# Order of weight loads, low-part splits and the first spread product at the start of a dense gated stage

## The chip, the cores and the metric

One Trainium2 chip, one of its cores. The metric is the device time of one execution in microseconds, the median of the runs shown. "Clock" is the clock that the chip grants TensorE, as a share of full speed; it has two levels, 1.2 and 2.4 GHz (0.50 and 1.00 in the rows).

## The reference, cut to what matters

Three stages follow each other. Attention with a hash mask gives x (1536 tokens of 512). A mixture of 8 experts routes every token to one expert. The last stage, which the change touches, is a gated dense network over all tokens:

```python
def _moe2_ref(x, w_gate, w_val, w_out, rms_g):          # x (1536, 512), d_ff 1536
    rms = np.sqrt(np.mean(x * x, axis=-1, keepdims=True) + 1e-06)
    xn = x / rms * rms_g
    g = xn @ w_gate
    silu = g * (1.0 / (1.0 + np.exp(-g)))
    val = xn @ w_val
    return (silu * val @ w_out).astype(np.float32)
```

## The kernel before, in words

**Number format.** Every fp32 operand of a large product is split in two bf16 parts, a high one (the upper half of the fp32 word, read in place for weights) and a low one (the rest). A product is three bf16 matmuls: high by high, high by low, low by high. For weights GpSimd computes the low parts: split(k) for the experts (L1353), split_group(n) for a group of dense weights (L1360, four instructions), split_out(f) for one of 12 blocks of the output weights wo (L1379).

**Experts.** Ten blocks (8 experts and 2 for what overflows), each with a hidden and an output product. Their 20 weight items of 2 MB pass through four ring slots. VectorE and ACT move results out of PSUM into hT and y (high part by ACT, low part by VectorE).

**Dense stage, loads.** w_gate and w_val are cut into four groups of 384 columns (WGROUPS). load_group(n) issues two DMAs of 768 KB (L447) into ring slot n, once slot_free says that the last expert item in that slot is used up: for group 0 output block 7, for group 1 the last hidden block, for groups 2 and 3 the last two output blocks. The output weights wo (3072 KB, L536) lie where xT was and wait for staged, the last copy out of xT. All of these are issued by SyncE on one queue, in program order; before, that order is group 0, wo, groups 1, 2, 3.

**Dense stage, scaling and splitting.** ACT multiplies a group by rms_g (scale_group, L935, four instructions); group 0 ahead of the copies of the last y block, group 1 behind them, groups 2 and 3 in the steps 2 and 5 (SPLIT_AT). GpSimd splits each group behind its scaling, in the order: the 20 expert items, split_group(0), split_group(1), a wait for wo and y, OUT_AHEAD = 3 times split_out, a wait for the three diagonals (diag_ready), then the steps. In step n it computes the low part of s (s_lo, L1399), then split_out(n + OUT_AHEAD) while there are blocks left, and in steps 2 and 5 split_group(2) and (3).

**Dense stage, norms.** TensorE computes the Gram blocks y'y of the tokens, 128 at a time, in three rounds of 512 (token_norms, L771 to L773). VectorE takes the diagonals (L1260, L1261), then for all 12 x 128 tokens together a chain of short operations on 12 elements per partition: L1263 to L1265 give the mean, ACT the square root (L953), L1267 to L1272 reciprocal, one Newton step and the gate. L1274 writes three fp32 diagonal matrices, one per round, each of which raises diag_ready. spread(c) on TensorE (L781) multiplies a matrix of ones by diagonal c: the factors of 512 tokens, in every partition. ACT copies them to inv_at (take_spread, L959).

**Dense stage, steps.** There are 36 steps, three rounds of 12 blocks of d_ff. gate_and_value(n) runs two halves of 12 matmuls (L796 to L798): the gate half (a = 0) raises gate_half, the value half (a = 1) raises gv_ready. VectorE: gp = gate x inv_at (L1281); ACT: the sigmoid (L979); VectorE: silu (L1283) and sv = value x silu (L1289), which raises sv_ready; ACT: s_hi (through the helper at L851); GpSimd: s_lo. PSUM banks of the steps alternate, so gate_and_value(n) waits for sv(n - 2). project(n) (L804 to L806, 12 matmuls) accumulates over d_ff and follows gate_and_value(n + 2); it waits for wo_lo of its block and for s_lo(n), and project(0) also for all three inv_at.

**TensorE's order**, written out by hand: the last expert output, the token norms, gate_and_value(0), spread(0), gate_and_value(1), spread(1), spread(2), then for n = 2 to 35 gate_and_value(n) and project(n - 2), and the last projections.

Of the kernel before, what the change touches and what calls it, by code (L numbers as in the profile page):

```python
# [43 lines left out]
ROUNDS = NTOK // GROUP  # L44
# [5 lines left out]
GC = GF * P  # L50
GWORDS = 2 * KD * GC
SPLIT_AT = [2, 5]
OUT_AHEAD = 3

PENALTY = 2.0 ** 20
NO_MATCH = -2.0 ** 18
# [87 lines left out]
def build(nc, qk, v, proj, w_router, w1, w2, w_gate, w_val, w_out, rms_g, consts, out):  # L144
# [11 lines left out]
    def sem(name):  # L156
        return ctx.enter_context(nc.semaphore(name))

    with ctx:
# [127 lines left out]
        def bank(i):  # L287
            return psum[:, i, :]
# [80 lines left out]
        diag_ready = sem("diag_ready")  # L369
# [19 lines left out]
        def _(sp):  # L389
# [54 lines left out]
            def load_group(n):  # L444
                k = 2 * BLOCKS + n
                for a, w in enumerate((w_gate, w_val)):
                    sp.dma_start(group_of(ring[k % RING])[:, a, :, :],  # L447
                                 w[:, n * GC:(n + 1) * GC].rearrange("(j p) f -> p j f", p=P))\
                        .then_inc(w_loaded[k % RING], 16)

            def slot_free(k):

                for u in range(BLOCKS):
                    if item_of_hidden(u) == k - RING:
                        sp.wait_ge(h_ready, KF * (u + 1))
                    if item_of_output(u) == k - RING:
                        sp.wait_ge(y_ready, KD * (u + 1))
# [72 lines left out]
            for n in range(WGROUPS):  # L530
                slot_free(2 * BLOCKS + n)
                load_group(n)
                if n == 0:

                    sp.wait_ge(staged, BLOCKS - 1)
                    sp.dma_start(wo[:, :, :], w_out.rearrange("(j p) n -> p j n", p=P)).then_inc(wo_loaded, 16)  # L536
# [6 lines left out]
        def _(pe):  # L543
# [152 lines left out]
            for u in range(BLOCKS):  # L696
                n = pe.value_load(table[0:1, T_COUNT + u:T_COUNT + u + 1], min_val=1, max_val=WMAX)
# [80 lines left out]
            def spread(c):  # L778

                pe.wait_ge(diag_ready, c + 1)  # L780
                mm(bank(SPREAD_BANK[c]), ones32[:, :], gram[c].rearrange("p t c -> p (t c)"), start=True, stop=True)\  # L781
                    .then_inc(spread_ready, 1)

            def gate_and_value(n):
                c, f = n // KF2, n % KF2
                g, cols = f // GF, slice((f % GF) * P, (f % GF + 1) * P)
                if c == 0 and f % GF == 0:
                    pe.wait_ge(w_split, 2 * BLOCKS + g + 1)
                if n >= 2:

                    pe.wait_ge(sv_ready, n - 1)
                for a in range(2):
                    o = bank(2 * (n % 2) + a)
                    for j in range(KD):
                        yh, yl = y_hi[:, j, c * GROUP:(c + 1) * GROUP], y_lo[:, j, c * GROUP:(c + 1) * GROUP]
                        mm(o, w_up[g][:, a, j, cols], yh, start=(j == 0), stop=False)  # L796
                        mm(o, w_up[g][:, a, j, cols], yl, start=False, stop=False)  # L797
                        last = mm(o, w_low[g][:, a, j, cols], yh, start=False, stop=(j == KD - 1))  # L798
                    last.then_inc(gv_ready if a else gate_half, 1)

            def project_tile(n, t):
                c, f = n // KF2, n % KF2
                hh, hl = s_hi[n % 3][:, t * P:(t + 1) * P], s_lo[n % 3][:, t * P:(t + 1) * P]
                mm(bank(4 + t), hh, wo_up[:, f, :, 1], start=(f == 0), stop=False)  # L804
                mm(bank(4 + t), hl, wo_up[:, f, :, 1], start=False, stop=False)  # L805
                mm(bank(4 + t), hh, wo_lo[:, f, :], start=False, stop=(f == KF2 - 1))\  # L806
                    .then_inc(finished if n == STEPS - 1 else projected, 1)
# [15 lines left out]
            for c in range(ROUNDS):  # L823
                token_norms(c)
            gate_and_value(0)
            spread(0)
            gate_and_value(1)
            spread(1)
            spread(2)
            for n in range(2, STEPS):  # L830
                gate_and_value(n)
                if n < STEPS - 1:
                    project(n - 2)
# [459 lines left out]
        def _(pool):  # L1293
# [83 lines left out]
            def split_out(f):  # L1377

                G.tensor_tensor(wo_lo[:, f, :], wo[:, f, :], wo_up[:, f, :, 1], ALU.subtract).then_inc(wo_split, 1)  # L1379
# [2 lines left out]
            split_group(1)  # L1382
            pool.wait_ge(wo_loaded, 16)
            pool.wait_ge(y_ready, KD * (BLOCKS - 1))
            for f in range(OUT_AHEAD):
                split_out(f)
            pool.wait_ge(diag_ready, ROUNDS)

            pool.wait_ge(gate_in, 16)

# [6 lines left out]
            for n in range(STEPS):  # L1397
                pool.wait_ge(shi_ready, n + 1)
                G.tensor_tensor(s_lo[n % 3][:, :], sv[n % 2][:, :], s_hi[n % 3][:, :], ALU.subtract).then_inc(slo_ready, 1)  # L1399
                if n + OUT_AHEAD < KF2:  # L1400
                    split_out(n + OUT_AHEAD)
                if n in SPLIT_AT:
# [29 lines left out]
```

## Time and profile before

| | us |
|---|---|
| median of 3 runs | 724.87 (724.82 to 725.48) |
| profiled execution, its own time | 726.79 |
| profiled execution, span | 725.0 |
| TensorE busy in the span | 649.1 |
| GpSimd busy | 406.1 |
| VectorE busy | 374.0 |
| ACT busy | 293.4 |

The profile is of one execution. Its time line counts from the first instruction; all stretches and starts below are in us on that line. The dense stage takes from the token norms, shortly before 420 us, to the end. A row of a time line gives start, duration, engine, source line, output and inputs, how many instructions stand in the row, and in brackets how long the engine had been idle and what released it. Matmuls overlap: the duration of one in a row is longer than the distance from start to start.

### The profile page before, as it was taken

To read this page: it belongs to the slowest core of one execution; us is meant where nothing else is said; L and a number is where in the kernel's file an instruction comes from. 1 tells how busy PE (TensorE), PEld (TensorE's weight loads), DVE (VectorE), ACT (ScalarE), POOL (GpSimd) and SP (SyncE) were. 2 spreads that over 40 slices of the span, in tenths; PEclk is the share of its full clock that TensorE was granted. 3 is DMA by queue.
4 is the path that set the end of the run, shared out by engine and by line. 5 is a ranking of instruction groups with operands and counts; after the bars stand their busy time and mean duration, and the time that the engine had idled before them with its cause. 6 is when DMAs were issued, how large, how long until landed. Compare 5 with 4: busy or idle time off the path is not lost.

```text
span 725.0 us, 14952 instructions
## 1 busy us (share of the span) xinstructions
PE 649.1 (90%) x6334; PEld 420.9 (58%) x6370; DVE 374.0 (52%) x655; ACT 293.4 (40%) x496; POOL 406.1 (56%) x246
## 2 busy tenths in 40 slices
PE   3799999999996059999999798999999999999997
PEld 1256666666675059999998773444444444444442
DVE  6778888988873636444456555323222222322221
ACT  1355655655563006666668833331121111121112
POOL 5377777876876499788979963662122111141112
PEclk9999999999999569999999679999999999999999
DMA  6886495674593373786678990000001000010001
GB/s 183 225 213 123 129 218 105 158 189 102 120 353 152 117 234 121 261 292 242 250 258 303 341 321 1 0 1 1 0 7 54 0 1 1 0 59 1 0 1 58
DMA packets 48626, 94.13 MB, mean 130 GB/s; under 512 B 18000, under 2 KB 22224, under 8 KB 47536
## 3 DMA queue, kind: packets, MB, share of 16 engines
q1 hardware_dynamic: 46640, 86.87, 40.0%
q0 software_dynamic: 1920, 6.31, 2.3%
q8 instruction: 50, 0.82, 0.5%
q14 instruction: 16, 0.13, 0.1%
HBM read 79.88 MB, written 6.30 MB: 119 GB/s over the span
## 4 chain that ended last, share of the span: by engine, by line
PE 75%; DVE 14%; DMA 3%; issue 2%; ACT 2%; POOL 2%; SPq 1%; POOLq 0%; DVEq 0%; ACTq 0%
PE psum L797 8%; PE psum L796 8%; PE psum L798 8%; PE psum L804 4%; PE psum L805 4%; PE psum L806 4%; PE psum L579 3%; PE psum L748 3%; PE psum L749 3%; PE psum L747 3%; PE psum L728 3%; PE psum L729 3%; PE psum L730 3%; DVE psum L1063 2%; PE psum L593 2%
## 5 line engine op out<-in xcount | busy, mean ns | idle before, releaser
L1399 POOL TENSOR_TENSOR s_lo<-sv,s_hi 128x512 bf16<-128x512 f32 x36 | 41.6, 1156 | 204.7 <-ACT s_hi L851 204.5
L1324 POOL TENSOR_TENSOR probs_lo<-probs 128x768 bf16<-128x768 f32 x80 | 118.6, 1491 | 60.6 <-ACT probs L889 60.4
L1353 POOL TENSOR_TENSOR low<-ring 128x4096 bf16<-128x4096 f32 x20 | 140.0, 7015 | 17.8 <-DMA ring<-in_moe_w 17.8
L889 ACT ACTIVATE probs<-psum 128x384 f32<-128x384 f32 x192 | 92.6, 490 | 71.9 <-PE psum L594 69.2
L797 PE MATMUL psum<-y,ring 128*128 128x512 bf16 x284 | 108.1, 381 | 0.4
L798 PE MATMUL psum<-y,low 128*128 128x512 bf16 x282 | 107.1, 380 | 0.2
L796 PE MATMUL psum<-y,ring 128*128 128x512 bf16 x280 | 106.6, 381 | 0.3
L1281 DVE TENSOR_TENSOR gp<-psum,inv_at 128x512 f32<-128x512 f32 x36 | 24.9, 692 | 151.2 <-PE psum L798 149.7
L1063 DVE TENSOR_REDUCE psum<-psum 128x1 f32<-128x768 f32 x96 | 88.5, 960 | 15.8 <-PE psum L579 15.2
L979 ACT ACTIVATE sig<-gp 128x512 f32<-128x512 f32 x36 | 22.7, 630 | 140.2 <-DVE gp L1281 140.2
L613 PE MATMUL psum<-value,probs 128*128 128x73 bf16 x576 | 69.1, 199 | 2.8 <-POOL probs_lo L1324 2.1
L747 PE MATMUL psum<-hT,ring 128*128 128x0 bf16 x320 | 68.2, 233 | 3.0 <-POOL low L1353 3.0
L908 ACT ACTIVATE hT<-psum 128x512 bf16<-128x512 f32 x80 | 46.8, 599 | 58.8 <-PE psum L730 58.5
L614 PE MATMUL psum<-value_lo,probs 128*128 128x72 bf16 x576 | 69.0, 195 | 0.0
L615 PE MATMUL psum<-value,probs_lo 128*128 128x73 bf16 x576 | 69.0, 197 | 0.0
L748 PE MATMUL psum<-hT,ring 128*128 128x0 bf16 x320 | 68.2, 233 | 0.0
L749 PE MATMUL psum<-hT,low 128*128 128x0 bf16 x320 | 68.1, 233 | 0.0
L593 PE MATMUL psum<-head 128*128 128x384 bf16 x192 | 64.4, 336 | 1.1 <-ACT head L851 0.5
L1232 DVE SCALAR_TENSOR_TENSOR hT<-psum,hT 128x512 bf16<-128x512 f32 x80 | 53.7, 689 | 19.5 <-ACT hT L908 18.3
L594 PE MATMUL psum<-head 128*128 128x384 bf16 x192 | 63.6, 331 | 0.0
L728 PE MATMUL psum<-window,ring 128*128 128x0 bf16 x288 | 59.8, 228 | 4.3 <-DVE hT L1232 2.1
L613 PEld LDWEIGHTS psum<-value,probs 128*128 128x128 bf16 x576 | 56.0, 97 | 10.6 <-POOL probs_lo L1324 2.9
(196 smaller groups left out, 1477.2 us busy)
## 6 DMA issues: line engine op xcount, KB each, us to landing
ring<-in_moe_w SPq DMA_DIRECT2D x20, 2048.0 KB, 8.6
pair_in<-in_qk SPq DMA_DIRECT2D x8, 1152.0 KB, 5.5
head<-in_qk SPq DMA_DIRECT2D x16, 384.0 KB
head<-in_qk SPq DMA_DIRECT2D x32, 192.0 KB, 5.3
head<-pair_in SPq DMA_DIRECT2D x32, 192.0 KB, 3.6
rows_in<-sorted_x SPq DMA_DIRECT2D x12, 257.0 KB, 4.6
value<-in_v SPq DMA_DIRECT2D x16, 192.0 KB, 5.8
ring<-in_moe_w_gate SPq DMA_DIRECT2D x4, 768.0 KB, 11.3
```

The costliest lines, as they stand in the source:

```text
L613: mm(o, p_hi, value_up[b][:, kt, :], start=(kt == 0), stop=False)
L728: mm(o, w_hi, xh, start=(j == 0), stop=False)
L747: mm(o, w_hi, hh, start=(f == 0), stop=False)
L748: mm(o, w_hi, hl, start=False, stop=False)
L749: last = mm(o, w_lo, hh, start=False, stop=(f == KF - 1))
L796: mm(o, w_up[g][:, a, j, cols], yh, start=(j == 0), stop=False)
L797: mm(o, w_up[g][:, a, j, cols], yl, start=False, stop=False)
L798: last = mm(o, w_low[g][:, a, j, cols], yh, start=False, stop=(j == KD - 1))
L889: nc.scalar.activation(probs[h % 2][:, t, half * HALF:(half + 1) * HALF], bank(ST_BANK + n % 2)[:, 0:HALF], ACT.Exp, scale=SCALE).then_inc ...
L1063: V.reduce_max(row_max[:, t // 2, t % 2:t % 2 + 1], psum[:, first:first + 2, 0:HALF], AX.XY).then_inc(s_free, 1)
L1324: G.tensor_tensor(probs_lo[par][:, t, :], probs[par][:, t, :], probs_up[par][:, t, :], ALU.subtract)\
L1353: G.tensor_tensor(low[k % RING][:, :], ring[k % RING][:, :], upper[k % RING][:, :, 1], ALU.subtract)\
```

## The change

Three edits. SyncE issues the output weights behind group 1 instead of behind group 0. GpSimd waits for the three diagonals before its first split_out instead of after, and does two ahead of the steps instead of three, so that the split_out of block n + 2 (was n + 3) stands in step n. TensorE issues spread(0) between the gate half and the value half of step 1 instead of between steps 0 and 1.

```diff
--- before.py
+++ after.py
@@ -50,7 +50,7 @@
 GC = GF * P
 GWORDS = 2 * KD * GC
 SPLIT_AT = [2, 5]
-OUT_AHEAD = 3
+OUT_AHEAD = 2
 
 PENALTY = 2.0 ** 20
 NO_MATCH = -2.0 ** 18
@@ -530,7 +530,7 @@
             for n in range(WGROUPS):
                 slot_free(2 * BLOCKS + n)
                 load_group(n)
-                if n == 0:
+                if n == 1:
 
                     sp.wait_ge(staged, BLOCKS - 1)
                     sp.dma_start(wo[:, :, :], w_out.rearrange("(j p) n -> p j n", p=P)).then_inc(wo_loaded, 16)
@@ -797,6 +797,8 @@
                         mm(o, w_up[g][:, a, j, cols], yl, start=False, stop=False)
                         last = mm(o, w_low[g][:, a, j, cols], yh, start=False, stop=(j == KD - 1))
                     last.then_inc(gv_ready if a else gate_half, 1)
+                    if n == 1 and a == 0:
+                        spread(0)
 
             def project_tile(n, t):
                 c, f = n // KF2, n % KF2
@@ -823,7 +825,6 @@
             for c in range(ROUNDS):
                 token_norms(c)
             gate_and_value(0)
-            spread(0)
             gate_and_value(1)
             spread(1)
             spread(2)
@@ -1382,9 +1383,9 @@
             split_group(1)
             pool.wait_ge(wo_loaded, 16)
             pool.wait_ge(y_ready, KD * (BLOCKS - 1))
+            pool.wait_ge(diag_ready, ROUNDS)
             for f in range(OUT_AHEAD):
                 split_out(f)
-            pool.wait_ge(diag_ready, ROUNDS)
 
             pool.wait_ge(gate_in, 16)
```

## Rows read from the trace of the kernel before

**Rows 1.** The page: GB/s moved by DMA, in 40 slices of 18.1 us.

```profile
GB/s 183 225 213 123 129 218 105 158 189 102 120 353 152 117 234 121 261 292 242 250 258 303 341 321 1 0 1 1 0 7 54 0 1 1 0 59 1 0 1 58
```

**Rows 2.** Busy time by stretch: length, PE, PEld, DVE, ACT, POOL, clock, DMA share, GB/s.

```profile
436.00:438.00 2.00, 0.12 (x1) 0.12 (x2) 1.86 (x6) 0.25 (x2) 0.46 (x1) 1.00 0.00 0
438.00:440.00 2.00, 2.00 (x4) 0.58 (x5) 1.03 (x2) 0.28 (x1) 0.00 (x0) 0.55 0.00 0
...
460.00:480.00 20.00, 19.94 (x92) 8.91 (x92) 6.17 (x8) 5.34 (x8) 9.07 (x8) 1.00 0.00 1
```

**Rows 3.** Time line of TensorE, 430 to 448 us.

```profile
430.19 0.38 PE L797 MATMUL psum<-y,ring 128*128 128x512 bf16 x1
...
434.93 0.38 PE L798 MATMUL psum<-y,low 128*128 128x512 bf16 x1
437.88 1.80 PE L781 MATMUL psum<-ring,ones 128*128 128x512 f32 x2 [2.57 <-DVE ring L1274]
439.48 0.63 PE L796 MATMUL psum<-y,ring 128*128 128x512 bf16 x1
...
445.72 1.88 PE L781 MATMUL psum<-ring,ones 128*128 128x512 f32 x4
447.65 0.38 PE L797 MATMUL psum<-y,ring 128*128 128x512 bf16 x1
```

**Rows 4.** Time line of VectorE (DVE), 431 to 443 us.

```profile
431.69 0.38 DVE L1263 TENSOR_TENSOR ssq<-ssq,gi 128x12 f32<-128x12 f32 x1
432.10 1.39 DVE L1264 TENSOR_TENSOR ssq<-ssq,gi 128x12 f32<-128x12 f32 x1
433.53 0.96 DVE L1265 TENSOR_SCALAR mean<-ssq 128x12 f32<-128x12 f32 x1
...
435.52 0.96 DVE L1269 TENSOR_TENSOR root<-root,inv 128x12 f32<-128x12 f32 x1
...
436.73 0.17 DVE L1271 TENSOR_TENSOR inv<-root,inv 128x12 f32<-128x12 f32 x1
...
437.14 1.90 DVE L1274 TENSOR_TENSOR ring<-cst,inv 128x512 f32<-128x512 f32 x3
...
442.54 0.69 DVE L1289 TENSOR_TENSOR sv<-psum,silu 128x512 f32<-128x512 f32 x1
```

**Rows 5.** GpSimd (POOL): its time line, and the page's group of s_lo.

```profile
415.09 5.74 POOL L1360 TENSOR_TENSOR low<-ring 128x768 bf16<-128x768 f32 x4
427.72 5.75 POOL L1360 TENSOR_TENSOR low<-ring 128x768 bf16<-128x768 f32 x4 [6.88 <-ACT ring L935]
433.42 3.04 POOL L1379 TENSOR_TENSOR wo_lo<-wo 128x512 bf16<-128x512 f32 x3
...
L1399 POOL TENSOR_TENSOR s_lo<-sv,s_hi 128x512 bf16<-128x512 f32 x36 | 41.6, 1156 | 204.7 <-ACT s_hi L851 204.5
```

**Rows 6.** DMA issues (SyncE); landings of wo, then of group 0's halves.

```profile
405.56 1.20 SPq L447 DMA_DIRECT2D ring<-in_moe_w_val  x1
406.80 0.51 SPq L536 DMA_DIRECT2D wo<-in_moe_w_out  x1
409.65 3.10 SPq L447 DMA_DIRECT2D ring<-in_moe_w_gate  x1
412.79 3.49 SPq L447 DMA_DIRECT2D ring<-in_moe_w_val  x1
...
DMA to landing us min/median/max: 15.7/15.7/15.7
...
DMA to landing us min/median/max: 5.1/6.2/7.2
```

**Rows 7.** Time line of ACT, 416 to 435 us.

```profile
416.20 2.43 ACT L851 ACTIVATE y<-psum 128x512 f32 x4
426.71 3.42 ACT L935 ACTIVATE ring<-ring,gain 128x768 f32<-128x768 f32 x4 [8.07 <-DMA ring<-in_moe_w_val]
...
434.53 0.21 ACT L953 ACTIVATE root<-mean 128x12 f32<-128x12 f32 x1 [3.10 <-DVE mean L1265]
```

## The prediction

> **What bounds the kernel now.** I read the page's slices first (40 of 18.1 us). What the DMAs move falls from 321 GB/s in slice 24 to 1 in the next: at 435 us the weights are in [rows 1]. The change touches the stage that begins about there, so I took stretches next. From 460 us on TensorE is busy 19.94 of 20 us at clock 1.00 [rows 2]: a microsecond won ahead of that is won at the end, and making another engine faster behind it wins nothing. The hole is just ahead: in 436 to 438 us TensorE is busy 0.12 of 2 us, and in the 2 us after it is full, but at 0.55, a mixture with mostly its lower level (1.2 of 2.4 GHz) [rows 2].
>
> **The hole on TensorE's own time line** [rows 3]. Step 0 runs from its second matmul, L797 at 430.19, to its 24th, L798 at 434.93. That is 22 places, 0.2155 us each, so its slot ends at 435.15. Then nothing until the first spread product, L781 at 437.88, which was released by the first diagonal (VectorE, L1274): 2.73 us. That spread takes 1.60 us until L796 at 439.48, and the 24 matmuls of step 1 take 6.24 us until 445.72, where 24 x 0.2155 = 5.17 is their price at the upper level. Spreads 1 and 2 follow; L797 stands at 447.65, and one place is taken off for the L796 ahead of it, which has no record: step 2 starts at 447.43, the two spreads took 1.71, 0.86 each at the upper level. From 435.15 to 447.43 that makes 2.73 + 1.60 + 6.24 + 1.71 = 12.28 us. Of these 2.73 are waiting, and (1.60 - 0.86) + (6.24 - 5.17) = 1.81 are the lower clock that came with it.
>
> **Why the diagonal is late** [rows 4, 5]. VectorE's chain on 12 elements starts at 431.69. An undisturbed link takes 0.17 us, 0.21 from start to start (as at 436.73). L1264 takes 1.39, L1265 0.96, L1269 0.96, and L1263 0.38. GpSimd runs split_group(1) until 427.72 + 5.75 = 433.47, then three split_out from 433.42 to 436.46, so about 434.43, 435.45 and 436.46 are their ends. L1264 ends at 433.49, L1265 at 434.49, L1269 at 436.48, each within 0.06 us of the end of a GpSimd instruction: they were held until it was through.
> The page "SBUF — State Buffer" of the Trainium skill, section "SBUF: two separate sides", says so in general: a VectorE operation with two SBUF inputs, or in a two-port mode, and a GpSimd operation take a shared pair of ports as an exclusive lock, for a whole instruction. The trace agrees, by those ends. By that rule all of the excess leaves once GpSimd is quiet; if the cause were another, the diagonal would stay where it is, and the gain below would be 0.15 us smaller.
>
> **Part 1: group 1 ahead of the output weights.** No bytes and no DMAs are added; one of 3072 KB moves behind two of 768 KB on SP's queue. Now wo is issued at 406.80 and lands 15.7 us later, at 422.5; the halves of group 1 are issued at 409.65 and 412.79 [rows 6], and the second releases ACT's scaling at 426.71 [rows 7], 13.9 us later. They can't be issued sooner, because SP waits there for the last hidden block to leave the slot. But they will have only group 0 ahead of them. Bounds for the landing: from the halves of group 0, which took 5.1 and 7.2 us [rows 6], to 13.9, no gain. I take 7, at the near end, since that queue was as short: 417 to 418 us. ACT is free at 418.6 (y's last four copies start at 416.20 and take 2.43 [rows 7]) and scales until 422; GpSimd ends split_group(0) at 415.09 + 5.74 = 420.83 [rows 5] and splits group 1 until about 426.6. That lies beside the token norms on TensorE and is free there. Were the cover gone, a piece of it (5.75 / 4 = 1.4 us) could hold one of VectorE's gram operations; the last gram, which sets the chain's start, isn't out of TensorE before 429.97, when step 0 begins. The price is that wo lands later: 1.5 MB at the 341 GB/s of slice 23 [rows 1] is 4.6 us, so about 427. For it waits split_out(0) on GpSimd, and for that project(0), which stands behind step 2, at 447.43 + 5.17 = 452.6 now. SP gets no new wait (staged is long reached), groups 2 and 3 keep their order, and the bytes end at 435 as now, where the earlier of the two is wanted by ACT some 14 us later.
>
> **Part 2: split_out behind the third diagonal, two ahead instead of three.** It takes 3.04 us of GpSimd out of VectorE's chain, and part 1 takes split_group(1) out of it. The chain without delays: three links from 431.69, 432.32; the root on ACT 0.21 [rows 7] and some 0.07 for the two hand-overs, 432.60; the reciprocal, taken as a link, and five links, 1.26; the first diagonal with its hand-over 437.88 - 437.14 = 0.74. Sum 434.6, against 437.88 now. All three diagonals take 1.90, so they stand at 435.8, and the two split_out run to 437.9 with nobody waiting. Behind the added wait on GpSimd are these two, gate_in (which VectorE used at 431.69 already) and the stream of s_lo, whose first waits for s_hi(0), after 442. One split_out (1.0 us) is added to the steps, in the tenth. GpSimd idles 204.7 us ahead of its 36 s_lo, 5.7 a step [rows 5], so it is hidden; steps 2 and 5, with split_group besides, carry what they did.
>
> **Part 3: spread(0) between the halves of step 1.** No instruction is added. TensorE goes on from step 0: 435.15 + 12 x 0.2155 = 437.73. The diagonal is there at 434.6, or at 437.88 at worst: a wait of 0 or 0.15. Spread 0.86 (438.59), second half 2.59 (441.18), spreads 1 and 2 1.71 (442.89). Step 2 starts at 442.89 instead of 447.43, **4.54 us earlier**. Two roads lead there: with parts 1 and 2 alone, the diagonal at 434.6 would be ahead of 435.15 as well. So I expect part 3 alone to bring nearly all, parts 1 and 2 alone too, and all together no more than either.
>
> **What is late next.** Step 2 needs sv(0). Now that ends at 442.54 + 0.69 = 443.23 [rows 4], 3.75 us behind the spread's slot (439.48). After: 438.59 + 3.75 = 442.34, 0.55 us ahead of 442.89: the thinnest margin of the plan. If a split_out (1.0 us) held silu(0), TensorE would wait 0.5 us; with the diagonals on time GpSimd is idle then. project(0), after at 448.06, needs three spreads copied and s_lo(0) (1.16 us behind s_hi(0), at about 444.2) and has 3 us to spare.
>
> **Sum.** The profiled execution has a span of 725.0 and a time of 726.79. Minus 4.54: 720.46 and 722.25. It lies 1.9 us over the median of 724.87, from which I start: 724.87 - 4.5 = 720.4. Unknown: the diagonal 0 to 0.15, sv(0) 0 to 0.5, a second change between data types on TensorE 0 to 0.2 (a quarter of a spread), and the 0.66 us by which the three times differ; together 719.6 to 721.3.
>
> **Rivals.** A measurement of this kernel can tell 0.2%, 1.45 us, from no change.
> - **The clock falls anyway (0.07).** If the spread's fp32 passes take it down, and not the idle time, only the 2.73 is won and 1.81 stays: 722.1. Against it: around the two spreads at 445.72 nothing falls; L797 at 447.65 takes 0.38 us as at 430.19, where L796 at 439.48 took 0.63 [rows 3]. The page "TensorE: Matmul & The Clock Gate" of the Trainium skill, section "Part 1: The HAM clock gate", has the clock set by how busy the array has been recently, which would keep it up here; the trace agrees so far.
> - **The gain is eaten ahead of the stage (0.05).** Up to 430 us TensorE waits on ACT and GpSimd in turns. ACT's copies of the last y stand right behind the scaling of group 0, whose second half landed at 405.56 + 7.2 = 412.8 [rows 6], just when ACT came free for it. Group 0 later by 3 us is 3 us at the end: 723.4. Against it: after the change fewer bytes are under way beside group 0, not more.
> - **The output weights come late: slower (0.03).** wo stands behind group 1, and if the queue isn't served in order, behind groups 2 and 3. split_out(0) waits for wo, project(0) for split_out(0). It costs from the point where wo lands after 448.06 - 1.0 = 447.0, and outweighs the gain from 451.6 on. Landing at 455, it gives 724.87 + 3.4 = 728.3. Against it: no bytes move after 435 [rows 1].
> - **Parts 1 and 2 do not what they say (0.05, same time).** Group 1 lands as late as now, split_group(1) holds L1264 until 433.5, and the first diagonal follows at 435.9, still ahead of 437.73: 720.4 to 720.7.
> - **The forecast (0.80).**
>
> The range 719.4 to 722.2 holds the forecast with its unknowns, the fourth rival and the first; the others and the tails stay out. Faster by over 0.2% (under 723.4): 0.92, within 0.2% 0.05, slower 0.03.
>
> **What would show it.** In the changed kernel no wait at L781; granted clock 1.00 from 430 us to the end; L1264, L1265 and L1269 at 0.17 us; split_group(1) at about 421 us and split_out behind the third diagonal; step 2 starts 4.5 us earlier, and what follows moves with it. Wrong would be a wait of TensorE for sv, a low clock after the spread, project(0) waiting for wo_lo, or a step 0 that starts at another time than 429.97.

## The result, and the profile after

| | before | after |
|---|---|---|
| median of 13 runs, us | 725.67 (724.82 to 728.78) | 723.12 (721.32 to 725.15) |
| ratio | | 0.996, 95% interval 0.9945 to 0.9975 |
| profiled execution, span | 725.0 | 721.4 |
| profiled execution, its own time | 726.79 | 723.22 |

The change makes the kernel faster by 0.4%, which is 2.9 us by the ratio; its interval runs from 1.8 to 4.0 us. Forecast were 4.5 us. So the direction was right and the size was not, and 723.12 lies above the range of 719.4 to 722.2.

The time line of TensorE in the changed kernel, one fence from step 0 to step 2, answers [rows 3]:

```profile
431.14 0.38 PE L797 MATMUL psum<-y,ring 128*128 128x512 bf16 x1
...
438.48 0.38 PE L798 MATMUL psum<-y,low 128*128 128x512 bf16 x1
438.69 1.02 PE L781 MATMUL psum<-ring,ones 128*128 128x512 f32 x2
439.55 0.38 PE L796 MATMUL psum<-y,ring 128*128 128x512 bf16 x1
...
442.14 1.88 PE L781 MATMUL psum<-ring,ones 128*128 128x512 f32 x4
444.07 0.38 PE L797 MATMUL psum<-y,ring 128*128 128x512 bf16 x1
```

No bracket stands behind L781: it waits for nothing, and all matmuls around it take 0.38 us. Step 0 starts one place ahead of the first row, at 430.92, and step 2 one place ahead of the last, at 443.86. VectorE's chain answers [rows 4]:

```profile
432.64 0.17 DVE L1264 TENSOR_TENSOR ssq<-ssq,gi 128x12 f32<-128x12 f32 x1
432.85 0.17 DVE L1265 TENSOR_TENSOR ssq<-ssq,gi 128x12 f32<-128x12 f32 x1
433.05 0.17 DVE L1266 TENSOR_SCALAR mean<-ssq 128x12 f32<-128x12 f32 x1
...
433.97 0.17 DVE L1270 TENSOR_TENSOR root<-root,inv 128x12 f32<-128x12 f32 x1
...
434.79 1.90 DVE L1275 TENSOR_TENSOR ring<-cst,inv 128x512 f32<-128x512 f32 x3
...
442.56 0.69 DVE L1290 TENSOR_TENSOR sv<-psum,silu 128x512 f32<-128x512 f32 x1
```

(From VectorE's part on, line numbers are one higher than before.) Every short operation now takes 0.17 us. GpSimd shows why, against [rows 5]:

```profile
415.05 11.43 POOL L1361 TENSOR_TENSOR low<-ring 128x768 bf16<-128x768 f32 x8
436.86 2.04 POOL L1380 TENSOR_TENSOR wo_lo<-wo 128x512 bf16<-128x512 f32 x2 [10.38 <-DVE ring L1275]
```

Groups 0 and 1 are split in one go until 426.5, then GpSimd is quiet for 10.38 us, in which the whole chain fits.

Three segments will describe a trace of this kernel: **A**, start to step 0; **B**, step 0 to step 2; **C**, step 2 to the end. Before: A 429.97, B 17.46, C 277.57. After: A 430.92, B 12.94, C 277.54. B lost 4.52 us, where the sum said 4.54. C moved with TensorE. A took 0.95 us back. Was that the change's doing, or was the sum made from an execution that isn't typical? The experiments ask that first. "Theory 1" and "theory 2" below are these two answers: A scatters by itself, or the change makes A longer.

### The profile page after: what moved, and what is told of

It is laid out like the page before. It is cut to its first block, busy times and chain, and to the rows that moved or that the text cites. A ratio compares the mean times of both kernels' runs of the same rounds, so it can differ in the third digit from the quotient of the medians.

```text
span 721.4 us, 14952 instructions
## 1 busy us (share of the span) xinstructions
PE 650.0 (90%) x6334; PEld 421.5 (58%) x6370; DVE 371.1 (51%) x655; ACT 292.7 (41%) x496; POOL 406.3 (56%) x246
## 4 chain that ended last, share of the span: by engine, by line
PE 77%; DVE 13%; issue 3%; DMA 3%; ACT 2%; POOL 2%; SPq 1%; POOLq 0%; DVEq 0%; ACTq 0%
PE psum L797 9%; PE psum L798 9%; PE psum L796 9%; PE psum L806 4%; PE psum L807 4%; PE psum L808 4%; PE psum L579 3%; PE psum L747 3%; PE psum L749 3%; PE psum L748 3%; PE psum L728 3%; PE psum L730 3%; PE psum L729 3%; PE psum L593 3%; PE psum L594 2%
## 5 line engine op out<-in xcount | busy, mean ns | idle before, releaser
L1354 POOL TENSOR_TENSOR low<-ring 128x4096 bf16<-128x4096 f32 x20 | 139.9, 7014 | 17.7 <-DMA ring<-in_moe_w 17.6
L747 PE MATMUL psum<-hT,ring 128*128 128x0 bf16 x320 | 69.0, 235 | 2.2 <-POOL low L1354 2.2
L748 PE MATMUL psum<-hT,ring 128*128 128x0 bf16 x320 | 68.9, 235 | 0.0
```

Source lines behind the costliest of these rows:

```text
L747: mm(o, w_hi, hh, start=(f == 0), stop=False)
L748: mm(o, w_hi, hl, start=False, stop=False)
L1354: G.tensor_tensor(low[k % RING][:, :], ring[k % RING][:, :], upper[k % RING][:, :, 1], ALU.subtract)\
```

## The experiments

Every kernel here, other than the three single traces of the kernel before, was timed beside the kernel before on the same chip, and its ratio is to those runs. The kernels were not all on one chip, so a difference between two of them is safer by their ratios than by their times. "Mean" is over the runs of that kernel.

### The two kernels again

**The changed kernel a second time.** No edit.

> The changed kernel a second time. Three segments are read in every trace: A, start to step 0 of the dense stage (429.97 us before, 430.92 after); B, step 0 to step 2 (17.46 before, 12.94 after); C, step 2 to the end (277.57 and 277.54). Theory 1 (the change is worth 4.5 us in B, and what is missing at the end is A scattering from run to run for reasons that have nothing to do with the change): B is 12.9 again, A somewhere between 428 and 432, the median 3.5 to 4.5 us under before. Theory 2 (the change itself makes A longer by 1 to 2 us, through the transfers or GpSimd): A again 431 or more, the median 2 to 3 us under before.

**The kernel before a second time.** No edit.

> The kernel before a second time, for its own scatter. Theory 1: B 17.2 to 17.6, A differs from 429.97 by as much as A of the changed kernel does from one trace to another (0.5 us or more), and the place where A differs is one where the granted clock differs. Theory 2: A is 430.0 within 0.3.

Measured: the changed kernel 722.76 median of 12 (721.27 to 724.59), ratio 0.996 again (0.9944 to 0.9977), against 725.55 for 35 runs of the kernel before (723.0 to 729.59). A 428.99, B 12.93, C 277.58. So A isn't 431 or more, and in this trace it is below the 429.97 of before, which speaks against theory 2; the next two experiments speak against it too. The median, 2.8 us under before, missed the 3.5 to 4.5 of theory 1. The kernel before gave 725.96 (12 runs, 723.16 to 729.13) and the surprise, in B. Its time line of TensorE:

```profile
433.88 0.38 PE L798 MATMUL psum<-y,low 128*128 128x512 bf16 x1
435.95 1.12 PE L781 MATMUL psum<-ring,ones 128*128 128x512 f32 x2 [1.69 <-DVE ring L1274]
436.91 0.38 PE L796 MATMUL psum<-y,ring 128*128 128x512 bf16 x1
```

The wait is 1.86 us from the end of step 0's last slot (2.73 in the first trace), the matmul behind the spread takes 0.38 us instead of 0.63, and the granted clock is 1.00 in every stretch from 426 us on. B is 14.89. That trace of the same program is 2.57 us better in B than the one I had summed over. Theory 1 expected 17.2 to 17.6 here: it missed too. The scatter isn't only in A.

### One part at a time

**Part 3 alone.**

```diff
+                    if n == 1 and a == 0:
+                        spread(0)
...
             gate_and_value(0)
-            spread(0)
```

> Part 3 alone: spread(0) between the halves of step 1, loads and split_out as before. Prediction: the diagonal still comes late, 7.9 us after the start of step 0, against 7.76 for the first half of step 1: a wait of up to 0.2 us, clock stays at the upper level, B = 13.0 to 13.3, gain 4.2 to 4.5 us. By theory 1 its time equals that of the whole change within 0.5 us. By theory 2 it has A as before and is 1 to 2 us faster than the whole change.

Measured: 722.79 (720.96 to 725.66), ratio 0.9958 (0.994 to 0.9976), the same as the whole change. B 12.93. Its chain on VectorE is as hindered as before (L1265 and L1266 0.96 and 0.97 us), and its first diagonal is started at 437.96, 6.17 us behind step 0; it doesn't matter, since L781 has its place only at 439.56, and no wait is listed for it. With the hand-over of 0.74 the diagonal was there 6.9 us behind step 0, where 7.9 had been expected and with it a B of 13.0 to 13.3: the same hindered chain is a microsecond shorter here than in the first trace. A is 431.79, the longest of all versions with a part of the change, though this one moves no transfer and no GpSimd work: theory 2 had asked for an A as before and a time 1 to 2 us under the whole change.

**Parts 1 and 2 alone.**

```diff
-                if n == 0:
+                if n == 1:
...
+            pool.wait_ge(diag_ready, ROUNDS)
             for f in range(OUT_AHEAD):
                 split_out(f)
-            pool.wait_ge(diag_ready, ROUNDS)
```

(with OUT_AHEAD = 2)

> Parts 1 and 2 alone: group 1 ahead of wo, split_out behind the diagonals, spread(0) between steps 0 and 1 as before. The chain without delays brings the first diagonal 4.6 us after the start of step 0, ahead of the 5.17 of the step: no wait, B = 12.9 to 13.1, time that of the whole change. By theory 2 it carries the whole loss in A (431 or more). If the diagonal is late after all, a wait of 0.1 to 1 us shows at L781 and B is longer by that.

Measured: 722.81 (722.4 to 723.51), ratio 0.9968 (0.9951 to 0.9984), B 12.93, A 430.18. Either road leads to the same place, and the loss that theory 2 put into the transfers (A of 431 or more) isn't there.

**Part 1 alone.**

```diff
-                if n == 0:
+                if n == 1:
 
                     sp.wait_ge(staged, BLOCKS - 1)
```

> Part 1 alone: group 1 ahead of wo, three split_out as soon as wo has landed (about 427), so 427 to 430 us, ahead of VectorE's chain at 431 to 432. If that holds the chain is free, B = 12.93 and the time that of the whole change: part 2 is worth nothing. If wo lands at 429 or later, the split_out meet the chain and B is 13 to 15.

Measured: 723.06 (721.51 to 724.15), ratio 0.9966 (0.9951 to 0.9981), B 12.93. GpSimd:

```profile
416.60 11.44 POOL L1360 TENSOR_TENSOR low<-ring 128x768 bf16<-128x768 f32 x8
428.00 3.04 POOL L1379 TENSOR_TENSOR wo_lo<-wo 128x512 bf16<-128x512 f32 x3
```

The three split_out end at 431.04; the chain starts at 433.24. The order in which SyncE issues its DMAs is enough, by itself, to clear VectorE's way in this trace.

**Part 2 alone.**

```diff
+            pool.wait_ge(diag_ready, ROUNDS)
             for f in range(OUT_AHEAD):
                 split_out(f)
-            pool.wait_ge(diag_ready, ROUNDS)
```

(with OUT_AHEAD = 2)

> Part 2 alone: split_out behind the diagonals, group 1 behind wo as before. split_group(1) still holds VectorE's chain until it ends, 2.4 to 3.5 us after the start of step 0, then the chain runs free: first diagonal 5.5 to 6 us after the start of step 0, wait 0.3 to 0.9 us, no low clock, B = 13.2 to 13.9. Mean 0.3 to 0.9 us over the whole change's.

Measured: 723.86 (721.63 to 725.85), ratio 0.9972 (0.9954 to 0.9991), B 13.75. GpSimd, then VectorE:

```profile
427.99 5.74 POOL L1360 TENSOR_TENSOR low<-ring 128x768 bf16<-128x768 f32 x4 [6.46 <-ACT ring L935]
```

```profile
432.31 1.44 DVE L1263 TENSOR_TENSOR ssq<-ssq,gi 128x12 f32<-128x12 f32 x1
433.79 0.17 DVE L1264 TENSOR_TENSOR ssq<-ssq,gi 128x12 f32<-128x12 f32 x1
```

L1263 is held until 433.75, where split_group(1) ends (433.73), and all links behind it are short. That is the delay taken apart: one holder is left, and one link pays. B is 0.82 over the undisturbed 12.93 (a wait of 0.72 from the end of the slot), and the mean is 723.84 against 722.91 for the changed kernel on its second set of runs, another chip: 0.9 us, the upper end of what was expected. By the ratios it is 0.9 us as well (0.9972 against 0.996), and their intervals overlap, so the time alone doesn't show the difference; B does, in one trace.

### The wait, filled with work

The kernel before, with matmuls that nothing reads in the place where TensorE waits; its output isn't touched by them.

```diff
             gate_and_value(0)
+            for _ in range(10):
+                mm(bank(7), ones[:, :], y_hi[:, 0, 0:GROUP], start=True, stop=True)
             spread(0)
```

> The kernel before with ten extra 128x512 matmuls (bank 7, overwritten at once) between step 0 and spread(0): TensorE works where it waited, 10 x 0.2155 = 2.16 us. It computes nothing more than that. Theory 1b (the kernel before waits in every execution, but the clock falls after the wait only in some): B = 12.93 plus the wait, at least 2.16, so 15.1 to 15.7, in every execution; no clock below 1.00 from 430 us on; the mean 0.3 to 1.0 us under before. Theory 1c (the clock falls in nearly all executions and the trace of before is typical): mean 1.8 us under before. If filling buys nothing at all, the low clock is not the waiting's doing.

Measured: 725.84 median (723.81 to 727.27), ratio 1.0004 (0.9988 to 1.002); mean 725.82, against 725.58 for 29 runs of the kernel before. B 15.15, clock 1.00 from 428 us on, no wait at L781. In this trace the diagonal was started at 438.55, so it was there at about 439.3, 2.1 us behind step 0's last slot (437.18): the extra matmuls fill a wait that was there, and the clock stays up. TensorE works 2.16 us more and loses nothing that can be measured. So the wait of the kernel before and what the clock costs with it come to about 2 us on average (0.8 to 3.1 by the interval of the ratio), if A is alike in both. Theory 1c, 1.8 us under before, is out. The 0.3 to 1.0 us that 1b expected did not show; the interval reaches down to 0.9 us, so they aren't excluded either. What did change is the spread: the slowest of the 12 runs took 727.27, where the 29 of the kernel before reach 729.22.

### Three more traces of the kernel before

> The kernel before, a third trace. Open: how long TensorE waits for the first diagonal in it (2.73 us and 1.86 us so far) and whether the clock falls after the wait (yes, no). From the ten extra matmuls, which cost nothing on average: in most executions a wait of 1.7 to 2.2 us without a fall, B 14.8 to 15.2; a fall only beside a longer wait.

> A fourth trace of it: as the third. If B is 17 or more in most of these, the low clock is the rule, and the missing 1.7 us lies elsewhere.

> A fifth trace of it: as the third. The wait should follow from where split_group(1) ends against the start of VectorE's chain: the later it ends, the longer the wait.

The three executions took 723.81, 723.97 and 729.08 us. With these, five traces of the kernel before lie side by side. "Late by" is the end of split_group(1) against the start of VectorE's chain (L1263).

| trace | own time | late by | wait of L781 | clock behind it | B | A |
|---|---|---|---|---|---|---|
| first | 726.79 | 1.78 | 2.73 | falls | 17.46 | 429.97 |
| second | 723.16 | 0.69 | 1.86 | stays | 14.89 | 428.92 |
| third | 723.81 | 0.61 | 1.78 | stays | 14.80 | 429.65 |
| fourth | 723.97 | 0.76 | 1.93 | stays | 14.95 | 429.65 |
| fifth | 729.08 | 1.51 | 2.47 | falls | 17.17 | 432.53 |

As expected, a longer "late by" goes with a longer wait, and the clock falls only beside the longer waits; B of 17 or more is not the rule. Take the third. GpSimd, then VectorE, to be laid beside [rows 5] and [rows 4]:

```profile
426.24 5.74 POOL L1360 TENSOR_TENSOR low<-ring 128x768 bf16<-128x768 f32 x4 [5.71 <-ACT ring L935]
431.93 3.03 POOL L1379 TENSOR_TENSOR wo_lo<-wo 128x512 bf16<-128x512 f32 x3
```

```profile
431.37 0.63 DVE L1263 TENSOR_TENSOR ssq<-ssq,gi 128x12 f32<-128x12 f32 x1
432.04 0.96 DVE L1264 TENSOR_TENSOR ssq<-ssq,gi 128x12 f32<-128x12 f32 x1
433.03 0.97 DVE L1265 TENSOR_SCALAR mean<-ssq 128x12 f32<-128x12 f32 x1
...
434.54 0.45 DVE L1268 TENSOR_TENSOR root<-inv,mean 128x12 f32<-128x12 f32 x1
435.03 0.17 DVE L1269 TENSOR_TENSOR root<-root,inv 128x12 f32<-128x12 f32 x1
```

The last piece of split_group(1) ends at 431.98 and lets L1263 go, at 432.00. The three split_out then hold L1264, L1265 and L1268, and are over at 434.96. In the first trace split_group(1) ended 1.8 us behind the chain's start, so L1263 had got through between two of its pieces and L1264 took the long hold; L1265 and L1268 came out behind the first and second split_out, and the third was still there for L1269 (0.96 us). The fifth has the pattern of the first:

```profile
434.25 0.17 DVE L1263 TENSOR_TENSOR ssq<-ssq,gi 128x12 f32<-128x12 f32 x1
434.46 1.32 DVE L1264 TENSOR_TENSOR ssq<-ssq,gi 128x12 f32<-128x12 f32 x1
435.82 0.97 DVE L1265 TENSOR_SCALAR mean<-ssq 128x12 f32<-128x12 f32 x1
...
437.32 0.46 DVE L1268 TENSOR_TENSOR root<-inv,mean 128x12 f32<-128x12 f32 x1
437.82 0.96 DVE L1269 TENSOR_TENSOR root<-root,inv 128x12 f32<-128x12 f32 x1
```

Its GpSimd row for split_group(1):

```profile
430.00 5.76 POOL L1360 TENSOR_TENSOR low<-ring 128x768 bf16<-128x768 f32 x4 [7.17 <-ACT ring L935]
```

These rows give the wait in all five traces. The chain starts 1.71 or 1.72 us behind step 0; then come "late by", 3.0 us of split_out, and what is left between the last split_out and the first diagonal's arrival at TensorE, 1.42 us in the first and fifth, 1.63 in the others, where one link more is left; the 5.17 us of step 0 are taken off. For the first that is 1.72 + 1.78 + 2.99 + 1.42 - 5.17 = 2.74 (2.73 in the rows), for the third 1.72 + 0.61 + 2.98 + 1.64 - 5.17 = 1.78.

The stretches of the fifth show the clock behind the wait, at 0.54 and 0.60, near the 0.55 in [rows 2]:

```profile
438.00:440.00 2.00, 0.00 (x0) 0.00 (x0) 1.86 (x5) 0.54 (x2) 0.75 (x1) 1.00 0.00 0
440.00:442.00 2.00, 1.83 (x2) 0.65 (x3) 1.32 (x3) 0.00 (x0) 0.00 (x0) 0.54 0.00 0
442.00:444.00 2.00, 2.00 (x7) 0.80 (x6) 0.69 (x1) 0.89 (x2) 0.00 (x0) 0.60 0.00 0
```

B is the wait plus 12.93 plus the clock's part: 17.46 - 12.93 - 2.73 = 1.80 and 17.17 - 12.93 - 2.47 = 1.77 where it fell, 0.10, 0.09 and 0.09 where it stayed. So the same program has two forms of this place, 2.2 to 2.7 us apart, and the first trace had shown the dearer one. The mean B of the five is 15.85; 15.85 - 12.93 = 2.92 us is what the change should bring by them, in the middle of the measured 1.8 to 4.0. Five traces are few, so that mean is a rough one.

How often each form comes can be estimated from the granted clock, averaged over the span, that is on record for 90 executions of the kernel before. A fall that costs 1.8 us is 3.6 us at half the clock and takes 0.5 x 3.6 / 725 = 0.0025 off that average. The third and fourth trace have 0.964, the first 0.962. Of the 90, 31 have 0.964 or 0.965 and a mean time of 724.3, and 34 have 0.962 and a mean of 726.4: 2.1 us apart, near the distance of the two forms. The other 25, the second and the fifth trace among them, lie from 0.947 to 0.960, where other stretches ran at the lower level too. So the two forms seem about equally frequent. That fits the account and doesn't prove it, since an average doesn't say where the clock was low.

Why A differs, from 428.92 to 432.53, lies for the most part ahead of the change. Of these 3.6 us, 3.0 are there already when ACT starts its first copy to hT, in the experts' first block (267.65 in the second trace, 270.69 in the fifth); from there to step 0 the five take 161.2 to 161.8. What makes the first stages differ was not looked into. The changed kernel's two traces:

| trace of the changed kernel | first hT copy on ACT | norms start | norms last | A |
|---|---|---|---|---|
| first | 268.33 | 420.15 | 10.77 | 430.92 |
| second | 267.86 | 418.79 | 10.20 | 428.99 |

Some 0.5 us are there before the experts' first block is through. Another 0.9 come by the start of the norms, and there the granted clock differs. First trace, then second:

```profile
396.00:400.00 4.00, 4.00 (x41) 4.00 (x40) 2.18 (x4) 4.00 (x4) 3.41 (x1) 0.50 1.01 334
400.00:404.00 4.00, 4.00 (x45) 4.00 (x44) 1.28 (x2) 1.64 (x4) 2.90 (x1) 0.75 1.04 394
...
424.00:426.00 2.00, 2.00 (x22) 2.00 (x21) 0.51 (x1) 0.00 (x0) 2.00 (x2) 0.52 1.05 384
```

```profile
396.00:400.00 4.00, 4.00 (x37) 4.00 (x36) 1.71 (x3) 4.00 (x4) 2.87 (x1) 0.57 0.88 310
400.00:404.00 4.00, 4.00 (x61) 4.00 (x59) 1.94 (x3) 1.74 (x4) 3.63 (x1) 1.00 1.03 380
424.00:426.00 2.00, 2.00 (x40) 2.00 (x38) 1.20 (x2) 0.00 (x0) 1.75 (x2) 1.00 1.07 376
```

In 424 to 426 us, inside the norms, TensorE issues 22 matmuls at 0.52 in the one and 40 at 1.00 in the other. The first of these stretches lie ahead of the first DMA that the change moves, at 406 to 411 us. That the low clock makes this part longer is argued from these rows; the next section tries it.

### A version that goes further

If the low clock ahead of the norms costs time, work that fills TensorE's waits there should win some. The changed kernel, with matmuls into a bank that nothing reads:

```diff
+            def keep_busy(count):
+                for _ in range(count):
+                    mm(bank(0), ones[:, :], hT[(BLOCKS - 1) % 2][:, 0, 0, :], start=True, stop=True)
+
+            pe.wait_ge(h_lo, KF * BLOCKS)
+            keep_busy(5)
             outputs(BLOCKS - 1)
+            keep_busy(6)
```

> The whole change, with five extra 128x512 matmuls ahead of the last expert output product and six behind it (bank 0, which nothing reads), where TensorE waits at the lower clock between 412 and 420 us. If A scatters because the clock comes back late in the token norms, the norms run at the upper level from their start or soon after: from their start to step 0 8.0 to 9 us instead of 10.1 to 10.8, mean 1 to 2.5 us under the whole change. If the clock stays low all the same, the extra matmuls delay the norms by up to 1 us and it is slower.

Measured: 721.03 (720.86 to 722.15, 6 runs), ratio to the kernel before 0.994 (0.9916 to 0.9963); the mean is 721.32, against 722.9 to 723.0 for the changed kernel's two sets. That is 1.6 us less, within the expected 1 to 2.5, but the intervals of the ratios (0.9945 to 0.9975 and 0.9944 to 0.9977 for the changed kernel) overlap this one, so a gain is likely and not shown. The norms took 9.05 us from their start to step 0, just over the 8 to 9 that were expected, since the clock was still at its lower level when they started (420.80) and came back in the stretch from 422 us on:

```profile
414.00:416.00 2.00, 1.92 (x15) 0.61 (x14) 1.15 (x2) 2.00 (x4) 2.00 (x2) 0.50 1.02 368
416.00:418.00 2.00, 2.00 (x81) 2.00 (x79) 0.00 (x0) 2.00 (x4) 2.00 (x2) 0.50 1.06 399
418.00:420.00 2.00, 1.76 (x20) 0.90 (x19) 1.86 (x4) 1.95 (x4) 2.00 (x3) 0.50 1.05 377
420.00:422.00 2.00, 2.00 (x15) 1.40 (x14) 0.63 (x2) 2.00 (x4) 2.00 (x2) 0.50 1.05 394
422.00:424.00 2.00, 2.00 (x31) 2.00 (x30) 0.00 (x0) 1.98 (x3) 2.00 (x2) 0.77 1.04 389
```

TensorE is listed as busy for 7.7 of the 8 us from 414 to 422 and stays at 0.50 all the same. The profiled execution (722.15) is the slowest of the six. From the first hT copy to step 0 it takes 160.90 us, against 162.59 and 161.13 in the changed kernel's two traces, so one trace each doesn't place the gain.

**The same with ACT's copies ahead of its scaling.**

```diff
-                keep_busy(6)
+                keep_busy(3)
...
-            scale_group(0)
             take_output_block(BLOCKS - 1)
-
+            scale_group(0)
             scale_group(1)
```

> The whole change with extra matmuls (five and three), and ACT's copies of the last y ahead of its scaling of group 0. The norms start about 1 us earlier against the expert part; split_group(1) falls on VectorE's chain again (431 us), but spread(0) has 3 us to spare, so B stays 12.93. Mean 0.5 to 1.5 us under the version with extra matmuls alone (721.3). If split_group(0) ends after the norms, step 0 waits for it and it is slower than that.

Measured: 721.26 (719.93 to 721.96, 6 runs), ratio 0.9924 (0.99 to 0.9948); the mean is 721.16. B 12.93 and no wait for split_group(0), but the mean is only 0.2 us under that of the version above, where 0.5 to 1.5 were expected: a miss. (By the ratios, each to the kernel before on its own chip, it is 1.2 us, with intervals that overlap widely.) In its trace ACT's copies start at 417.36, released by TensorE, whose last expert product waits for GpSimd's split of the last item (409.32 to 416.33). In the version above they started at 417.39, and that split ended at 415.60. The lag behind the split fell from 1.79 to 1.03 us, and a split that ended 0.7 us later in this execution hides it. Counted from the first hT copy, the norms do start 0.9 us earlier (150.9 us behind it against 151.9). Whether it pays on average isn't settled.

## Why the prediction was wrong in size and right in kind

- **The step that failed** is the term of 4.54 us in the sum. It comes from the part on the hole, where the stretch from the end of step 0 to step 2 was put at 12.28 us: "2.73 are waiting, and (1.60 - 0.86) + (6.24 - 5.17) = 1.81 are the lower clock that came with it". Both were read right, and they are the values of one execution. The mechanism was right, the size was not typical: in three of five traces the wait is 1.8 to 1.9 us, the clock stays up, and the place costs 1.9 to 2.0 us more than the undisturbed 12.93; in two it costs 4.2 to 4.5 more. So the gain is 1.9 to 4.5, 2.9 on average over five traces, and not 4.54.
- **The hints were there.** The sum itself notes that the profiled execution took 1.9 us more than the median of 724.87, and still takes off the median the whole gain of that slower execution. And the long links were explained by the ends of GpSimd's instructions. The start of split_group(1) hangs, through ACT's scaling, on the landing of group 1 (ACT's row names the DMA in all five traces, from 424.57 to 428.99), while the chain's start hangs on TensorE's norms (1.72 us behind step 0). These two don't keep step: "late by" was 0.6 to 1.8 us. In the second trace it was 1.1 us less than in the first, the wait was 0.9 us shorter, and the clock stayed up.
- **The start of the sum** was low too. The three runs shown gave 724.87, thirteen gave 725.67, and the other sets medians of 725.28, 725.55, 725.96 and 726.59. That is 0.8 us of the 2.7 by which 720.4 missed; 4.5 against 2.55 (725.67 - 723.12) is the rest, 1.9. The 0.66 us I allowed for the runs was the scatter of three; 35 runs spread over 6.6 us. The "719.6 to 721.3" is also not what its terms add up to: 720.33 with up to 0.85 on top and 0.66 either way is 719.7 to 721.8. The result lies above both.
- **Part 1** was right, and 1.4 us short on the landing: group 1 lands 8.4 us after the issue of its second half (410.82 to ACT's release at 419.18; taken were 7), wo at 411.37 + 16.3 = 427.7 (forecast 427). Nobody waits for wo.
- **Part 2** was right: chain 432.64 to the first diagonal's start at 434.79, 2.15 us, where 2.2 had been summed. Beside part 1 or part 3 it is worth nothing that could be measured, and alone 2.0 us by its ratio (0.7 to 3.3).
- **Part 3** was right to the hundredth: the spread's place 7.77 us behind step 0 (7.76), B 12.93 or 12.94 in the traces of all six kernels that have no wait there and no work added between steps 0 and 2.
- **What is late next** was right: sv(0) ended at 443.25, 0.6 us ahead of step 2.
- **"All together no more than either"** held: 722.76 for all parts, 722.79 for part 3, 722.81 for parts 1 and 2, 723.06 for part 1. That part 1 alone would do had not been said.
- **The rivals.** "The clock falls anyway" was wrong as a mechanism: it never fell in a trace without a wait here. Its price, gain 2.73, is near the result for another reason. "The gain is eaten ahead of the stage": step 0 did start at another time than 429.97, at 430.92 and then 428.99. But in the four traces in which the transfers are moved and no matmuls are added, A is 428.99 to 431.52, 430.4 on average, and in the eight with the transfers as before 428.92 to 432.53, 430.6 on average, so nothing shows that the change does it. A loss of some tenths of a microsecond isn't excluded by so few. None of the rivals was that the trace shown has the wait in its dearer form, which is the one that came true. That there are two forms is measured, by repeating the unchanged kernel; how often each comes is known from five traces and the estimate by the average clock.

## What to carry to other kernels

A gain that is a wait plus its consequences, summed over one profiled execution, is that execution's gain. Where the wait ends by a race between a DMA and an engine, ask what it would be if one of the two came a microsecond earlier, and carry that in the range. Profile the unchanged kernel more than once, and if the profiled execution is slower than the median, ask whether the extra time sits in the very place that the change removes. And where two independent edits each take the same wait away, one is enough: putting 2.6 us of ready work ahead of the wait needed no knowledge of who made it late.

## What the runs showed of the hardware that was not expected

- Small VectorE operations are let through by a row of GpSimd operations one at a time: each of the three split_out held one link in the five traces, and a link of 0.17 us took up to 0.97 for it (only the reciprocal, L1267, passed beside one, in 0.23, as it takes undisturbed). Under a piece of split_group, 1.43 us long, it took up to 1.44.
- One program's execution times spread over 6.6 us (723.0 to 729.59 in 35 runs), and in five traces A alone differed by 3.6 us, of which 3.0 are there at the experts' first copy to hT.
- The clock behind a wait: it was at the lower level after waits of 2.47 and 2.73 us, and at the upper one after 1.78, 1.86 and 1.93, at the same place of one program. The price of the fall was 1.8 us both times.
- In the version with extra matmuls TensorE was listed as busy for 7.7 of 8 us at the lower level before the clock rose. Of the 117 matmuls listed there, 96 are those of the overflow block's output (start to start some 0.03 us; the rows don't give their width).
